# High halves of queries and keys by a second, casting load from GpSimd

### Which function is being tuned?

```python
def reference(q, k, v, s, moe_w_in, moe_w_out, moe_g_ln, moe2_w_in, moe2_w_out):
    # attention: 4 batches x 8 heads, 576 tokens, head size 64, float32
    scores = (q @ k.transpose(0, 1, 3, 2)) / 8
    cum = np.cumsum(np.maximum(s, 0), axis=-1)
    bias = np.minimum(-(cum[..., :, None] - cum[..., None, :]), 0)
    scores = np.where(causal, -1e9, scores + bias)
    attn = softmax(scores)                       # sum + 1e-9
    x = (attn @ v).transpose(0, 2, 1, 3).reshape(2304, 512)
    # first MLP: 512 -> 1024 -> 512
    h = x @ moe_w_in
    solu = h * softmax(h)
    x = layer_norm(solu) * moe_g_ln @ moe_w_out
    # second MLP: 512 -> 2048 -> 512
    h = x @ moe2_w_in
    return (h * np.clip(h + 3, 0, 6) / 6) @ moe2_w_out
```

### Which lines change?

ScalarE's copies are gone. For each load GpSimd issues a second DMA of the same rows from DRAM into the high-half tile, where the destination type makes it cast from float32 to float32r, and the two subtractions wait for both loads. A table says at which of its slots GpSimd issues each. It waits first for the same scores as the raw load does. A tile of 64 bytes is put ahead of the large buffers, so that they begin at multiples of 128 bytes.

```diff
+QK_HI_AT = {}
+for _load in range(2 * (UNITS - PLAIN)):
+    if _load < 3:
+        QK_HI_AT.setdefault(QK_LOAD + _load, []).append(_load)
+    else:
+        _u, _e = PLAIN + (_load - 3) // 2, (_load - 3) % 2
+        QK_HI_AT.setdefault(BASE[_u] + (_e if FIRST_KIND[_u] else 2 * _e + 2) - 1, []).append(_load)
...
+        sb(ctx, "to_128_bytes", [P, 16])
...
-        qk_hi_done = sem("qk_hi_done")
+        qk_hi_loaded = [sem(f"qk_hi_loaded{p}") for p in range(3)]
...
+            def load_qk_hi(load):
+                u, e = PLAIN + load // 2, load % 2
+                p, c = buffer_of(load), kind(u)
+                if load >= 3:
+
+                    u_, e_ = PLAIN + (load - 3) // 2, (load - 3) % 2
+                    if FIRST_KIND[u_] or e_ == 1:
+                        pool.wait_ge(scores_ready, BASE[u_] + (e_ if FIRST_KIND[u_] else 4) + 1)
+                    else:
+                        pool.wait_ge(tail_half_ready, seconds(u_))
+                w = QW[c] + KN[c]
+                pool.dma_start(qk_hi[p][:, 0:w], (qk1, qk0)[c][head_of(u, e)]).then_inc(qk_hi_loaded[p], 16)
+
             def split_qk(u, e, behind):
 
                 load, c = load_of(u, e), kind(u)
                 p = buffer_of(load)
                 pool.wait_ge(*behind)
-                pool.wait_ge(qk_hi_done, load + 1)
+                pool.wait_ge(qk_loaded[p], 16 * loads_of_buffer(load))
+                pool.wait_ge(qk_hi_loaded[p], 16 * loads_of_buffer(load))
...
             for n in range(-2, END + 1):
                 t, r = STEP_AT.get(n, (None, None))
+                for load in QK_HI_AT.get(n, ()):
+                    load_qk_hi(load)
...
         @block.scalar
         def _(sc):
-            def split_qk(u, e):
-                load = load_of(u, e)
-                p, w = buffer_of(load), QW[kind(u)] + KN[kind(u)]
-                sc.wait_ge(qk_loaded[p], 16 * loads_of_buffer(load))
-                sc.activation(qk_hi[p][:, 0:w], qk_raw[p][:, 0:w], ACT.Copy).then_inc(qk_hi_done, 1)
-
...
-                for u, e in SPLIT_AT.get(n, ()):
-                    split_qk(u, e)
```

### Where does the old version spend its time?

One profiled execution on the slowest core, in us unless ns is written; L12 is line 12 of the kernel. 1 busy time (PEld: TensorE's weight loads), 2 busy tenths in 40 slices (PEclk: granted clock), 3 DMA queues, 4 the chain that ended last, 5 costly groups with the idle time before them and its releaser, 6 DMA issues.

```text
span 836.0 us, 13153 instructions
## 1 busy us (share of the span) xinstructions
PE 809.7 (97%) x4642; PEld 710.4 (85%) x4642; DVE 427.5 (51%) x964; ACT 389.7 (47%) x835; POOL 298.2 (36%) x450
## 2 busy tenths in 40 slices
PE   9988999999999999999999999999999999999998
PEld 8867897889889988998899988888888888888997
DVE  6777777777677787765542732232332222222212
ACT  5777777666766776652332522222222222222222
POOL 2665688765566886732862610000000000000000
PEclk9999999999999999999999999999999999999999
DMA  8643545443342544404032201000100010000100
GB/s 289 222 128 102 147 139 145 126 151 114 111 131 87 145 124 124 127 2 151 1 102 76 75 1 38 1 1 0 51 1 0 1 51 1 0 1 4 48 1 38
DMA packets 39840, 63.92 MB, mean 76 GB/s; under 512 B 4640, under 2 KB 22048, under 8 KB 39776
## 3 DMA queue, kind: packets, MB, share of 16 engines
q1 hardware_dynamic: 39776, 63.08, 23.8%
HBM read 58.27 MB, written 4.79 MB: 75 GB/s over the span
## 4 chain that ended last, share of the span: by engine, by line
PE 89%; DVE 4%; ACT 4%; issue 2%; POOL 1%; DVEq 0%; POOLq 0%; ACTq 0%
PE psum L1068 12%; PE psum L1028 11%; PE psum L1093 8%; PE psum L1091 8%; PE psum L1092 8%; PE psum L1112 8%; PE psum L1110 8%; PE psum L1111 8%; PE psum L995 5%; PE psum L962 5%; PE psum L945 2%; PE psum L946 2%; PE psum L1047 2%; ACT prob L1428 2%; PE psum L991 1%
## 5 line engine op out<-in xcount | busy, mean ns | idle before, releaser
L1377 DVE SCALAR_TENSOR_TENSOR act<-act,psum 128x512 f32<-128x512 f32 (+1 forms) x80 | 50.7, 634 | 257.5 <-ACT act L1541 257.4
L1541 ACT ACTIVATE act<-psum,three 128x512 f32<-128x512 f32 (+1 forms) x80 | 51.7, 646 | 274.9 <-PE psum L1093 274.3
L1093 PE MATMUL psum<-x_hi,w_lo 128*128 128x512 f32 (+1 forms) x320 | 119.0, 372 | 0.0
L1091 PE MATMUL psum<-x_hi,w_hi 128*128 128x512 f32 (+1 forms) x320 | 118.6, 370 | 0.0
L1092 PE MATMUL psum<-xT_lo,w_hi 128*128 128x512 f32 (+1 forms) x320 | 118.5, 370 | 0.0
L1112 PE MATMUL psum<-w_hi,g_lo 128*128 128x512 f32 x282 | 110.0, 390 | 0.0
L1110 PE MATMUL psum<-w_hi,g_hi 128*128 128x512 f32 x282 | 110.0, 390 | 0.0
L1111 PE MATMUL psum<-w_lo,g_hi 128*128 128x512 f32 x282 | 109.9, 390 | 0.0
L1428 ACT ACTIVATE prob<-prob,nmax 128x128 f32<-128x128 f32 (+4 forms) x144 | 83.5, 581 | 22.9 <-DVE nmax L1224 22.3
L1450 ACT ACTIVATE p_hi<-psum 128x384 fp32r<-128x384 f32 (+1 forms) x112 | 54.8, 504 | 80.4 <-PE psum L962 50.7
L1242 DVE TENSOR_TENSOR p_lo<-psum,p_hi 128x384 fp32r<-128x384 f32 (+1 forms) x112 | 62.8, 572 | 45.7 <-ACT p_hi L1450 45.6
(11 more groups left out here) (118 smaller groups left out, 1819.1 us busy)
## 6 DMA issues: line engine op xcount, KB each, us to landing
qk_raw<-qk SPq DMA_DIRECT2D x32, 480.0 KB, 3.4
bias<-cum_dram SPq DMA_DIRECT2D x80, 128.0 KB, 3.5
v_raw<-v_rows SPq DMA_DIRECT2D x32, 160.0 KB, 2.4
bias_tail<-cum_dram SPq DMA_DIRECT2D x32, 144.0 KB, 4.0
qk_raw<-qk SPq DMA_DIRECT2D x16, 256.0 KB, 2.7
w_raw<-w_in SPq DMA_DIRECT2D x16, 256.0 KB, 3.3
w_raw<-w_out SPq DMA_DIRECT2D x16, 256.0 KB, 4.2
qk_plain<-plain SPq DMA_DIRECT2D x8, 384.0 KB, 6.6
```

The source lines that it names most:

```text
L1091: pe.matmul(ps, w2_hi[f][:, cols], xh, start=(c_ == 0), stop=False)
L1093: last = pe.matmul(ps, w2_lo[f][:, cols], xh, start=False, stop=(c_ == NC - 1))
```

### How long did it take before?

| | |
|---|---|
| time, median of 3 | 837.82 us (837.06 to 839.18) |
| profiled execution | 837.83 us, span 836.0 us |
| TensorE busy | 809.7 us (97%) |
| VectorE busy | 427.5 us (51%) |
| ScalarE busy | 389.7 us (47%) |
| GpSimd busy | 298.2 us (36%) |
| moved by DMA | 63.92 MB |

### Faster or slower?

Change in run time: +0.15%.

The change made the kernel 0.15% slower: 839.36 us (median of 20 runs, 837.56 to 840.53) against 837.91 us before (20 runs, 836.62 to 839.21), ratio 1.0015 with an interval from 1.0008 to 1.0022. That is inside the range, but on the other side of the time before than was forecast. The profiled execution was a short one, 837.73 us with a span of 835.8 us, and the only one of the 20 whose granted clock was 1.00 throughout (0.992 to 0.998 in the others). So the two profiles have nearly the same span and the time must be looked for stage by stage.

A forecast was written before the change was run, and what follows sets the result against it. TensorE was taken to bound the stretch from 80 to 372 us, idling about 11.4 us there. From 837.8 us, 4.5 us of relief off and 1 us of new waits added gave 834.3 us, range 827 to 846 us.

The forecast's parts named there:

- The relief of ScalarE: From 80 to 372 us, taking 48 copies (41.8 us) off ScalarE saves about 60% of 7.6 us of TensorE waits, 4.5 us.
- The padding: Ahead of the large buffers: it moves addresses and no work, so it was given nothing.
- The cost on GpSimd: From 284 to 308 us, issues of 0.7 us make GpSimd just full; lag made up later, 1 us of new waits.
- The strongest way to the other side: Eight first-half units: issue plus landing holds GpSimd 1.4 us, each unit lags 1.6 us; 13 less 4.5 gives about 846 us.

### Why was the prediction wrong?

The main cause of the outcome: two parts of the change pull against each other. With the loads from GpSimd in place of ScalarE's copies, and without the padding, the kernel took 842.86 us against 837.92 before, 4.9 us more. With the 64 bytes of padding alone it took 834.76 us, 3.2 us less, which the second MLP accounts for. With both, the loads cost 839.36 - 834.76 = 4.6 us, and what is left of the two is about 1.5 us, a ratio of 1.0015. That the time lies inside the stated range is luck of this kind: the padding, which was given nothing, paid for part of a cost that was put too low and of a gain that did not come.

**The relief of ScalarE: forecast 4.5 us, worth about 0.9 us, and at another place.** This is the step that turned the forecast to the wrong side. The prediction gave the removed copies 60% of 7.6 us in which TensorE waited, from 80 to 372 us, for exponentials and for low halves of probabilities. With 45 of the 48 copies cut from about 0.99 to 0.20 us each and nothing else moved, the kernel took 834.81 us against 834.76 with whole copies (the padding in both), and TensorE waited for the same 4.3 and 3.3 us. A wait for an engine does not say that this engine is late because it is full. ScalarE idled 50 us for transposed probabilities from TensorE in front of its own next copy; the freed time lengthened that to 75 us. That the copies stood in the same in-order list was true, but in this stretch the list was not what ended last. It was only ahead of the stretch: from 20 to 36 us TensorE is busy 15.7 us in both kernels without the first copies and 14.7 to 14.8 us in all the others, by one wait of 0.9 to 1.0 us for exponentials.

**The padding: forecast nothing, worth 3.2 us.** That moving addresses moves no work was the reason, and it failed. The matmuls of the second MLP's first product went from 393 to 395 ns down to 389 ns (512 columns) by moving the large buffers by 64 bytes, and the stage from 401.3 to 398.0 us. TensorE is busy all of 436 to 826 us in this stage, so every nanosecond of 960 matmuls counts.

**The cost on GpSimd: forecast 1 us, it was 4.6 to 4.9 us.** The prediction held that 48 issues of 0.7 us would make GpSimd just full among the units with the first 256 rows, and that it would make up its lag behind them. The guess of an issue's length was high (0.58 us). But a lag that GpSimd makes up later is lost to TensorE, which is 97% busy: from 80 to 372 us it idled 15.8 us in place of 11.4, and of what it lost it got back only 0.6 us in the 64 us behind those units (busy 61.6 us before, 62.2 after). Issues of the same number, of 8 columns each to a spare tile that nobody waits for, raised that idle time to 12.8 us, by 1.4 of the 4.4 us. The waits ahead of them without an issue cost nothing (834.31 us).

The other 3 us come with what only the whole loads bring, and for this the prediction had no term, except in its way to the other side. One part is the landing, 4.0 to 5.9 us, for which the splits now wait too; two landings, of 4.3 and 6.5 us, lie on the chain of work from 104 to 146 us. The other is the added traffic: the prediction went by a mean busy share of DMA of 0.42, but from 110 to 140 us the share was 0.48 before and 0.79 after, and the loads of the bias, which GpSimd also waits for, landed after 4.4 us in place of 3.5. How the 3 us divide between the two was not run apart. In time the spare loads cost 2.4 us against the padding alone, but an estimated 1.5 us of TensorE's time there went to a stretch at half the granted clock, which lay at another place in the run with the waits alone. Why is open, and that stretch may have hidden waits, so the 1.4 us could be more.

The Trainium skill, in "DMA: Bandwidth & Descriptors", section "Anatomy of one DMA — SWDGE (gpsimd) path", calls the making of descriptors small and puts most of a transfer's fixed cost into its completion. The trace agrees as to size: an issue took 0.58 us for 4 KB and for 480 KB alike, and the 4 KB loads landed after 3.7 us. Small as it is, an issue in the list of an engine with little slack was not free: 48 of them made TensorE idle 1.4 us more.

**The strongest way to the other side** had the right mechanism, GpSimd falling behind in the units with the first 256 rows, with too large a size: it let an issue and its landing together hold GpSimd 1.4 us in every load, 13 us in all. By the trace the issue held it 0.58 us, and only 4 of the query splits waited for a landing, 3.8 us together.

### What carries over to other kernels?

Before crediting a relief, look at what the relieved engine waits for in front of the instructions that matter: if it idles there for the bottleneck engine, the relief only lengthens that idle time. Add work to an in-order helper engine by its fullest stretch, and count what the bottleneck loses there as all but lost. Where one engine is near full, test a shift of its buffers by itself: it may be worth more than the change that it came with. And before a difference of 1 or 2 us is put down to a cause, compare the granted clock of the two runs stretch by stretch.

### What did the runs show of the hardware that was not expected?

The rate of matmuls depended on where their operands lie in a row of memory, by 4 to 6 ns in 390, with the same instructions and a granted clock of 1.00 from 436 to 826 us. A shift by 64 bytes brought all three groups of the second MLP's first product to 389 ns. With a further 128 bytes the group whose moving operand is the low halves of x, which lie ahead of the padding and so had not moved along, went back to 395 ns while the other two stayed at 388 and 389; with 256 bytes it was at 389 again. So "multiples of 128" is not the whole rule; the distance between the operands seems to matter as well, which these few places do not settle. The Trainium skill, in "SBUF — State Buffer", section "Operand start alignment", states where operands may start and says that its runs timed nothing, so these numbers stand by themselves.
